# Local scores shifted by a TensorE product with a table of ones in pairs 0 to 3, and a rewritten front order

**Profile.** How to read it: one execution, slowest core, us unless ns; L and a number is a source line. 1 busy time by engine, 2 the same in 40 slices (tenths; PEclk the granted TensorE clock), 3 DMA queues, 4 the chain that set the end, 5 groups by cost and what they waited for, 6 DMA issues and landing times.

```text
span 679.3 us, 12769 instructions
## 1 busy us (share of the span) xinstructions
PE 669.2 (99%) x4755; PEld 596.0 (88%) x4755; DVE 437.2 (64%) x834; ACT 405.8 (60%) x857; POOL 205.5 (30%) x303
## 2 busy tenths in 40 slices
PE   7899999999999999999999999999999999999998
PEld 4678889889889898999999888998899998899986
DVE  7988986665653332448778879965555775655563
ACT  5778875665663755656666656654444756445544
POOL 6998764554423645402222140400000000000000
PEclk9999999999999999999999999999999999999999
DMA  8873422222000000447454444442222336322202
GB/s 303 289 228 100 149 79 77 78 77 79 25 1 1 1 1 12 175 140 262 142 179 169 175 154 176 163 149 109 109 109 108 126 141 237 133 109 108 109 2 93
DMA packets 20286, 82.78 MB, mean 122 GB/s; under 512 B 1920, under 2 KB 8064, under 8 KB 17152
## 3 DMA queue, kind: packets, MB, share of 16 engines
q1 hardware_dynamic: 20224, 81.96, 34.4%
HBM read 62.56 MB, written 19.40 MB: 121 GB/s over the span
## 4 chain that ended last, share of the span: by engine, by line
PE 94%; POOL 3%; issue 1%; DVE 1%; ACT 0%; POOLq 0%; ACTq 0%
PE ps L1784 29%; PE ps L1761 26%; PE ps L1627 15%; PE ps L1566 14%; PE ps L1609 2%; PE ps L1545 2%; PE ps L1477 1%; PE ps L1526 1%; PE ps L1460 1%; PE ps L1505 1%; PE ps L1488 1%; POOL vpairs L555 1%; POOL qgT L537 1%; PE ps L1589 1%; POOL gpr L567 1%
## 5 line engine op out<-in xcount | busy, mean ns | idle before, releaser
L1761 PE MATMUL ps<-y_parts,w_parts 128*128 128x384 f32 x1008 | 184.7, 336 | 0.0
L1761 PEld LDWEIGHTS ps<-y_parts,w_parts 128*128 128x128 f32 x1008 | 177.3, 188 | 3.8 <-ACT part L1011 0.2
L1784 PE MATMUL ps<-wo,g_hi 128*128 128x512 f32 x576 | 178.2, 390 | 0.0
L1784 PEld LDWEIGHTS ps<-wo,g_hi 128*128 128x128 f32 x576 | 107.5, 188 | 20.6
L1784 PE MATMUL ps<-wo,g_lo 128*128 128x512 f32 x288 | 113.0, 392 | 0.0
L1361 DVE TENSOR_TENSOR h<-ps,part 128x384 f32<-128x384 f32 x72 | 40.0, 555 | 99.8 <-PE ps L1761 99.5
L1627 PE MATMUL ps<-ln_hi,w_split 128*128 128x384 f32 x384 | 103.4, 339 | 0.0
L1011 ACT ACTIVATE part<-ps 128x384 f32<-128x384 f32 x72 | 35.2, 489 | 70.8 <-PE ps L1761 70.8
L1627 PEld LDWEIGHTS ps<-ln_hi,w_split 128*128 128x128 f32 x384 | 69.9, 188 | 0.0
L1566 PE MATMUL ps<-w_split,x_hi 128*128 128x512 f32 x272 | 68.7, 394 | 0.2
L1042 ACT ACTIVATE g_hi<-turn 128x384 fp32r<-128x384 f32 x96 | 49.7, 518 | 24.5 <-DVE turn L1375 24.5
(11 more groups left out here) (121 smaller groups left out, 957.4 us busy)
## 6 DMA issues: line engine op xcount, KB each, us to landing
w_parts<-w_kept SPq DMA_DIRECT2D x16, 1792.0 KB, 7.3
w_kept<-w_parts SPq DMA_DIRECT2D x8, 1792.0 KB, 6.7
qk_in<-in_qk SPq DMA_DIRECT2D x16, 586.0 KB, 4.5
vblk<-in_v_blocks SPq DMA_DIRECT2D x16, 384.0 KB, 5.8
v<-in_v_rows SPq DMA_DIRECT2D x16, 288.0 KB
result<-o_sb SPq DMA_DIRECT2D x18, 256.0 KB, 6.0
xT<-in_w_in SPq DMA_DIRECT2D x8, 512.0 KB, 7.8
raw_wo<-in_w_out SPq DMA_DIRECT2D x8, 512.0 KB, 8.6
```

Of the source, the lines that this page charges most:

```text
L1761: last = nc.tensor.matmul(product_ps(s, k), w[:, m, a, c, :], y_parts[:, n, b, c, :], start=(not adds and c == 0 and m == 0 and n == 0), s ...
L1784: last = nc.tensor.matmul(o_ps(tile), g[n][:, t * P:(t + 1) * P], wo[:, p, w, f, :], start=(first and m == 0), stop=(done and m == 2))
```

**Old kernel.**

- time, median of 3 runs: 680.62 us (680.47 to 680.88)
- the profiled execution: its own time: 681.08 us
- the profiled execution: span of the trace: 679.3 us
- busy share of the span: TensorE / VectorE / ScalarE / GpSimd: 99% / 64% / 60% / 30%
- granted TensorE clock: 0.999
- chain that ended last: TensorE / GpSimd / issue: 94% / 3% / 1%

**Computes.**

```python
def _attn_ref(q, k, v):                     # 4 x 8 heads, 576 positions, 64 wide
    # coarse: means of 4 neighbours, softmax attention, repeated 4 times
    out_d = sm_attn(mean4(q), mean4(k), mean4(v))
    out_up = np.repeat(out_d, 4, axis=2)
    # local: only keys at a distance under 4
    scores = np.where(np.abs(pos[:, None] - pos[None, :]) < 4, scale * q @ k.T, -1e9)
    scores = scores - np.max(scores, axis=-1, keepdims=True)
    attn = np.exp(scores)
    attn = attn / (np.sum(attn, axis=-1, keepdims=True) + 1e-09)
    return out_up + attn @ v

def _moe_ref(x, w_in, w_out, g_ln):         # 2304 tokens, 512 -> 1024 -> 512
    h = x @ w_in
    solu = h * softmax(h)
    return layer_norm(solu) * g_ln @ w_out

def _moe2_ref(x, w_in, w_out):              # 512 -> 2048 -> 512
    h = x @ w_in
    return (h * np.cos(h)) @ w_out
```

**Modification.** For pairs 0 to 3 VectorE takes the negated maxima (128 x 10). TensorE transposes them into PSUM, ScalarE copies the 10 x 128 values to SBUF, and TensorE adds their product with a table of ones and zeros (10 x 640, made once by VectorE from the identity) to the scores that stand in PSUM. The exponential of these pairs reads PSUM instead of SBUF. Pairs 4 to 15 keep VectorE's subtraction. Two of the three `keep_busy` calls between the first pairs go (4 and 2 products), the third stays. The orders of the front on all five queues are rewritten; some waits are added that go with them. Of ScalarE's list the first part is shown; further down, its four `split_out1` stand together ahead of the copies of pair 4's transposed probabilities. Declarations of semaphores and three waits added in `first_hidden` are left out.

```diff
@@ -196,6 +196,11 @@
         us = top[0]
         u = [place(f"u{n}", [P, FF1]) for n in range(3)]
 
+        at = [us + 2 * 4 * FF1]
+        spread = place("spread", [P, 2 * SLOTS, KEYS], F32, at)
+        peaks = [place(f"peaks{n}", [P, P], F32, at) for n in range(2)]
+        assert at[0] <= top[0]
+
         unused = place("unused", [P, FF1])
         attention = top[0]
         warm = place("warm", [P, 512], BF16)
@@ -276,6 +281,9 @@
         def t_ps(i, x):
             n = ((0, 2, 1, 3) if i < 2 else (1, 2, 2, 0) if i < FRONT else (3, 2, 1, 0))[x]
             return ps[:, pair_bank(i, n), 2 * P if x == 2 and not 2 <= i < FRONT else 0:512]
+
+        def peak_ps(i):
+            return ps[0:2 * SLOTS, 5 if i in (1, 2) else 4, 0:P]
 
         def sums_ps(i):
             return ps[:, pair_bank(i, 1), SLOTS * KEYS:SLOTS * KEYS + 2 * SLOTS]
...
@@ -437,31 +448,32 @@
 
             load_qk(0)
             load_qk(1)
+            load_v4(1)
             load_v4(0)
+            load_qk(2)
             load_vblk(0)
             load_in1(0)
-            load_v4(1)
-            load_qk(2)
+            load_v4(2)
+            load_qk(3)
+            load_vblk(1)
             load_in1(1)
-            load_qk(3)
+            load_in1(2)
+            load_qk(4)
+            load_in1(3)
             sp.dma_start(gs[:], g_ln).then_inc(g_loaded, DMA)
-            load_v4(2)
-            load_in1(2)
-            load_vblk(1)
             load_v4(3)
-            load_qk(4)
             load_vblk(2)
-            load_in1(3)
             load_qk(5)
-            load_v4(4)
             load_vblk(3)
             load_out1(0)
+            load_v4(4)
             load_vblk(4)
             load_v4(5)
             load_qk(6)
+            load_out1(1)
             load_vblk(5)
             load_v4(6)
-            load_out1(1)
+
             for i in range(7, PAIRS):
                 load_qk(i)
                 load_vblk(i - 1)
@@ -540,6 +552,7 @@
 
             def sum_k(i):
                 n = i % 2
+                pool.wait_ge(qk_loaded[n], DMA * (i // 2 + 1))
                 need(pool, k_summed, i)
                 src = qk_in[n][:, 1, PAD:PAD + S].rearrange("p (g r) -> p g r", r=2)
                 nc.gpsimd.tensor_tensor(pairs_k[:], src[:, :, 0], src[:, :, 1], ALU.add).then_inc(k_paired, 1)
@@ -666,35 +679,35 @@
             sum_q(0)
             sum_q(1)
             sum_v(0)
+            sum_q(2)
             group_probs(0)
-            sum_v(1)
-            sum_q(2)
             sum_k(2)
             group_probs(1)
+            sum_v(1)
             sum_q(3)
             sum_v(2)
-            group_probs(2)
             sum_k(3)
             split_quarter(0, 0)
+            sum_k(4)
+            group_probs(2)
             sum_q(4)
+            group_probs(3)
             sum_v(3)
-            group_probs(3)
-            sum_k(4)
+            sum_q(5)
             split_quarter(0, 1)
             split_in1(6)
+            split_in1(7)
             split_quarter(0, 2)
-            sum_q(5)
-            split_in1(7)
             split_quarter(0, 3)
             group_probs(4)
             sum_v(4)
+            split_x(1)
             sum_k(5)
-            split_x(1)
+            sum_v(5)
+            deviation(0)
+            group_probs(5)
             sum_q(6)
             sum_k(6)
-            deviation(0)
-            group_probs(5)
-            sum_v(5)
 
             for t in range(1, TILES):
                 i = pair_of(t)
@@ -744,7 +757,16 @@
             def local_exp(i):
                 n = i % 2
                 act.wait_ge(shifted, i + 1)
-                nc.scalar.activation(pr[n][:], pr[n][:], ACT.Exp, scale=D ** -0.5).then_inc(exp_ready, 1)
+                src = pr[n][:]
+                if i < FRONT:
+                    need(act, prT_ready, 4 * (i - 1))
+                    src = s_ps(i).rearrange("p b (s k) -> p b s k", k=KEYS)
+                nc.scalar.activation(pr[n][:], src, ACT.Exp, scale=D ** -0.5).then_inc(exp_ready, 1)
+
+            def copy_peak(i):
+                act.wait_ge(peakT_ready, i + 1)
+                need(act, shifted, i - 1)
+                nc.scalar.activation(peaks[i % 2][0:2 * SLOTS, :], peak_ps(i), ACT.Copy).then_inc(peak_copied, 1)
 
             def group_exp(i):
                 n = i % 2
@@ -880,57 +902,61 @@
             act.wait_ge(quarter_set, 1)
             nc.scalar.activation(dummy[:, 0:1], quarter[:], ACT.Exp)
+            copy_peak(0)
+            group_exp(0)
             local_exp(0)
-            group_exp(0)
-            split_in1(0)
+            copy_peak(1)
+            group_exp(1)
+            local_exp(1)
             copy_probsT(0, 0)
             copy_probsT(0, 2)
             copy_probsT(0, 1)
             copy_probsT(0, 3)
-            local_exp(1)
+            split_in1(0)
+            split_in1(1)
             copy_group_out(0)
-            group_exp(1)
-            split_in1(1)
-            split_in1(2)
             copy_probsT(1, 0)
             copy_probsT(1, 2)
+            copy_peak(2)
+            copy_probsT(1, 1)
+            copy_probsT(1, 3)
+            split_quarter(0, 0)
+            split_in1(2)
+            copy_group_out(1)
             split_in1(3)
-            copy_probsT(1, 1)
+            group_exp(2)
             local_exp(2)
-            group_exp(2)
-            copy_probsT(1, 3)
-            split_in1(4)
-            copy_group_out(1)
-            local_exp(3)
-            split_quarter(0, 0)
+            copy_peak(3)
+            group_exp(3)
...
@@ -1166,6 +1192,13 @@
                 nc.vector.tensor_tensor(pr[n][:], scores, peak.unsqueeze(3).broadcast_to([P, 2, SLOTS, KEYS]),
                                         ALU.subtract).then_inc(shifted, 1)
 
+            def local_max(i):
+
+                dve.wait_ge(scores_ready, i + 1)
+                peak = soft[i % 2][:, lmax].rearrange("p (b s) -> p b s", b=2)
+                nc.vector.tensor_reduce(peak, s_ps(i).rearrange("p b (s k) -> p b s k", k=KEYS), AX_X, ALU.max,
+                                        negate=True).then_inc(max_ready, 1)
+
             def group_max(i):
                 dve.wait_ge(gscores_ready, i + 1)
                 nc.vector.tensor_reduce(gstat_ps(i, 0), g_ps(i), AX_X, ALU.max).then_inc(gmax_ready, 1)
@@ -1268,40 +1301,42 @@
             nc.vector.memset(band_bf[0:KEYS, 0, 0:PAD], MASKED).then_inc(band_steps, 1)
             past = S + PAD - (NBLK - 1) * BLK
             nc.vector.memset(band_bf[KEYS:P, SLOTS - 1, past:KEYS], MASKED).then_inc(band_steps, 1)
+            nc.vector.tensor_copy(spread[0:2 * SLOTS], ident[0:2 * SLOTS, 0:2 * SLOTS].unsqueeze(2).broadcast_to(
+                [2 * SLOTS, 2 * SLOTS, KEYS])).then_inc(spread_set, 1)
 
             sum_k(0)
-            local_shift(0)
+            local_max(0)
             sum_k(1)
             group_max(0)
+            local_max(1)
+            group_max(1)
+            group_sums(0)
             local_probs(0)
-            group_sums(0)
-            local_shift(1)
-            split_in1(0)
-            group_max(1)
             local_probs(1)
             group_sums(1)
+            local_max(2)
             add_scales(0)
-            local_shift(2)
+            split_in1(0)
+            split_in1(1)
+            local_max(3)
             group_max(2)
-            local_shift(3)
+            split_in1(2)
+            add_scales(1)
+            split_in1(3)
             group_sums(2)
+            group_max(3)
             local_probs(2)
-            add_scales(1)
-            split_in1(1)
-            group_max(3)
+            group_sums(3)
             local_probs(3)
-            group_sums(3)
-            split_in1(2)
+            split_in1(4)
             add_scales(2)
-            split_in1(3)
-            split_in1(4)
-            local_shift(4)
             group_max(4)
             split_in1(5)
+            local_shift(4)
             add_scales(3)
             probs(4)
+            hidden_max(0)
             split_out1(0)
-            hidden_max(0)
             add_scales(4)
             times_hidden(0)
 
@@ -1463,6 +1498,25 @@
                                                 start=(i >= BANDED), stop=(s == SLOTS - 1 or i >= BANDED))
                 last.then_inc(scores_ready, 1)
 
+            def transpose_peaks(i):
+                pe.wait_ge(max_ready, i + 1)
+                if i == 2:
+                    pe.wait_ge(peak_copied, 2)
+                if i == 3:
+                    pe.wait_ge(out_added, 3)
+                nc.tensor.transpose(peak_ps(i), soft[i % 2][:, lmax], ident[:]).then_inc(peakT_ready, 1)
+
+            def shift(i):
+
+                pe.wait_ge(peak_copied, i + 1)
+                if i == 0:
+                    pe.wait_ge(spread_set, 1)
+                for h in range(2):
+                    last = nc.tensor.matmul(s_ps(i)[:, h, :], peaks[i % 2][0:2 * SLOTS, :],
```

(98 more changed lines are left out.)

**Estimate beforehand.** No engine alone was taken to limit the front, whose waits ran mostly through GpSimd; TensorE's gaps would absorb 1.9 us net work. GpSimd's 2.4 us of waits less 0.5 left about 1.9 us gain: 678.7 us, between 676.7 and 681.3.

**Effect.** Run time went up by 0.51%.

The changed kernel takes 684.81 us (median of 4 executions, 683.07 to 685.35) against 680.74 us; the ratio is 1.0051, with a 95% interval of 1.0039 to 1.0063. Measured again, later, it took 685.45 us against 681.12 us, a ratio of 1.0057 (1.0044 to 1.0070). It is slower by 4 us, and its executions lie further apart: 2.3 us against 0.4 us in the first measurement, 2.6 us against 1.5 us in the second.

The account below looks back on a forecast made before the run.

Parts of the forecast that it names:

- Where the change acts: TensorE has hardly a gap from about 60 us; only the second tile's product start, 45.67 us, can move.
- It loses six fillers at 0.26 us, 1.5 us: TensorE in the front: removing six filler products was counted as 1.5 us less work.
- 0.35 us each: TensorE, pairs 0 to 3: price per 320-column product; with a transpose 0.85 us a pair, 3.4 us for four.
- GpSimd stands less: GpSimd in the front: shorter waits from VectorE's freed time and pairs 0 and 1 side by side; about 1.9 us gained.
- its two waits of 2.4 us: GpSimd in the chain up to 31 us: 1.48 us for first coarse probabilities, 0.92 us for the third pair's load.
- 0.5 given back: Front: 0.5 us deducted from the gain because the first probabilities come after both pairs' maxima.
- The "issue" of 0.92 us in the chain: GpSimd in the front: taken as a 0.92 us wait for the third pair's load.
- VectorE's relief: VectorE in the front: loses four subtractions of 0.82 us, 3.3 us, and gains one table, an estimated 0.7 us.
- The strongest way to the other side: Front: GpSimd's and VectorE's orders only exchange waits, 1.9 us TensorE work on path, 682.5 us; slower by over 0.2%: 0.23.

Follow-up runs that it names:

- the new orders with VectorE's subtraction: Changed kernel plus four fillers, product, its transposes, copies and table removed, VectorE subtracting maxima in pairs 0 to 3: 683.07 us against 681.04 before, ratio 1.0037.
- four fillers in the last early gap: Changed kernel with four filler products put back before the transposes of pair 0's probabilities: 683.21 us against 681.04 before, ratio 1.0032.
- the product in one pass and four fillers: Changed kernel plus four fillers, table and copied maxima in fp32r so each product is one matmul: 682.04 us against 681.04 before, ratio 1.0024.

**Why the prediction was wrong.**

Forecast was a gain of 1.9 us, to 678.7 us; measured was a loss of 4.1 us. The main cause is TensorE's granted clock, which the forecast did not have in it: it fell in the front, to a mean of 0.62 of full speed from 13.7 to 18.2 us in the profiled execution. With the product of maxima and table of ones taken over 128 rows instead of 10 (zeros in the others), the columns and durations of TensorE's work unchanged, the clock stayed at 0.999 to 1.000 and the kernel took 681.83 us; as changed it had 0.993 to 0.995 and took 685.45 us on the same chip. That is 3.6 us of the 4.3 us that it lost there against 681.12 us before. The rest, 0.7 us, fits the added work and the later first probabilities told below; no run isolates it.

- Where the change acts: right. The forecast had it that the change can only move the moment at which the second token tile's product begins, from which on TensorE has hardly a gap. The difference lies wholly there. It moved from 45.67 to 47.63 us, and the span grew by 2.0 us in the same execution.
- "It loses six fillers at 0.26 us, 1.5 us": this is the step that failed. The fillers, `keep_busy` products whose result nobody reads, were counted as work that can go, and what they do for the clock was put at nothing. Taken out of the kernel before, with nothing else changed, they made it slower: six of eight executions ran with a mean clock of 0.995 and took 682.7 to 683.2 us, and the two whose clock held took 680.5 and 681.1 us, as with the fillers. The changed kernel took out six of them. Its TensorE did 10-row products with gaps of 0.65, 0.36 and 1.22 us between its early operations, and its clock fell to a mean of 0.62 of full speed from 13.7 to 18.2 us. Products over 128 rows, with no filler in any of these gaps, held the clock in 22 of 22 executions, and 10-row products with the gaps filled held it in 11 of 11. So in the changed kernel's order it took both, thin products and gaps; in other orders gaps without any such product went with a fall, too (the kernel before without its fillers, and the new orders with VectorE's subtraction in three of six executions). Which of the gaps matter is not settled.
- "0.35 us each" for a product of 320 columns: mis-sized by nearly two. It was scaled by columns from six records of coarse products, and these are three products of two records each. A pair's two products measured 1.27 us, 0.64 us each, so four pairs bring 5.1 us instead of 2.8, and net of the fillers TensorE gained about 4 us instead of 1.9. With the product over 128 rows, whose clock did not fall, TensorE's busy time up to the second tile's product is 39.92 us in place of 35.67, and its idle time 2.57 us in place of 5.50; the difference, 1.3 us, is what the second tile's product came later in that execution (46.99 us). That execution is one of the longer ones of its kind, as TensorE was slow at its start until about 6.9 us: its first local scores took 1.35 us instead of 0.81, so an estimated 0.5 us of the added busy time is that and not added work. The windows of the kernel before and of that run:

```profile
4.50:45.67 41.17, 35.67 (x625) 26.17 (x623) 35.25 (x73) 27.29 (x84) 36.68 (x52) 1.00 0.90 287
```

```profile
4.50:46.99 42.49, 39.92 (x638) 29.18 (x636) 32.50 (x70) 27.91 (x88) 37.00 (x50) 1.00 0.88 282
```

- "GpSimd stands less", by its two waits of 2.4 us less 0.5 given back: wrong. The "issue" of 0.92 us in the chain was read as a wait for a load, but in the timeline GpSimd is busy then with a sum that took 1.05 us. In exchange the new load order put the first pair's v behind the second's, and GpSimd now waits 0.98 us for it. Its waits for VectorE's coarse sums grew from 1.9 to 3.0 us. The first is the timeline of the kernel before, the second the list of GpSimd's waits in the changed kernel (engine, line, what it waited for: us, times, longest):

```profile
13.99 1.05 POOL L559 TENSOR_TENSOR vsums<-vpairs 72x256 f32<-72x256 f32 x1
15.01 0.66 POOL L529 TENSOR_TENSOR pairs_q<-qk_in 128x288 f32<-128x288 f32 x1
```

```profile
POOL gpr L580 <- DVE soft L1219: 3.0, 3, 1.1
POOL pairs_q L541 <- DMA qk_in<-in_qk: 1.5, 1, 1.5
POOL vpairs L568 <- DMA v<-in_v_rows: 1.0, 1, 1.0
```

- VectorE's relief: right in kind. Its table cost 0.48 us, and its busy time up to the second tile's product fell from 35.25 to 33.03 us. But the first pair's probabilities, now behind both pairs' maxima, reach TensorE at 13.71 us instead of 11.48, 2.2 us later; the forecast had given back 0.5 us for the first probabilities. From 10.72 us up to there the chain of waits runs through VectorE; from there on TensorE has hardly a gap, and what VectorE saves is off the path.
- The strongest way to the other side, 682.5 us by new orders that only trade waits and added work on the path: this is close to what the kernel takes at full clock, 681.8 to 682.1 us with the product over 128 rows. The forecast gave it too little weight, and did not see that the clock comes on top.

The Trainium skill, page "TensorE: Matmul & The Clock Gate", section "Why this matters for your kernels", says that a single matmul over 32 contraction rows takes as long as one over 128. The trace agrees, at 10 rows: the product took 1.34 us a pair with 10 rows and with 128. The same page, section "Part 1: The HAM clock gate (the "warmup" mystery)", says that the array's clock follows how busy it has been. The runs agree that the fillers hold it; what they show beyond that is that two kernels with the same columns, durations and gaps behind 9 us differed in it in all executions, where the edit between them is the rows that a product fills.

**What to carry to other kernels.**

Before taking filler work off a TensorE that is not yet saturated, or putting few-row products there, look at the granted clock stretch by stretch and execution by execution; this kernel's executions came to lie 2 us apart, with times that follow the mean clock, and that was the sign that it had lost it somewhere. Here the zero rows that made a thin product full cost no time on TensorE (1.34 us a pair either way) and kept the clock where fillers in all gaps cost work (681.8 and 682.1 us against 682.7). And count the records of an operation against its calls before taking a price from them: f32 products stood here as two records each.

**What was not expected of the hardware.**

- Rows, not only time, went with the clock: 10 rows, 0.993 to 0.997 in nine of nine executions; 128 rows with zeros in 118 of them, 0.999 to 1.000 in 22 of 22.
- The fall differs from execution to execution of one program. Without its fillers the kernel before kept the clock in two of eight; the new orders with VectorE's subtraction, where TensorE stood idle for 3.04 us in the traced execution, kept it in three of six. With four fillers in the last early gap the fall began at about 11 us in the traced execution, ahead of the 1.22 us gap that the changed kernel's trace had made suspect.
- What stays open: which part of the early sequence decides on the fall, whether the moment at which the clock rises at the start has a share in it, and the 0.7 us that remain at full clock. With the product in one pass and four fillers, four of ten executions came down to 681.3 us, 0.3 us above before, and the eight whose clock held have a median of 681.6 us; that may be the product's second pass, but the one-pass product was not run with 128 rows and no fillers, so it is not shown.
